# Token blocks of x turned by 32x32 VectorE block transposes instead of identity matmuls in the mixing stage

## The edit

The matmuls with the identity, the ScalarE copy of their result and the identity itself are gone. VectorE writes `xt` straight from `xT`: for each block of 128 tokens 16 transposes, each of 32 partitions by 3 x 32 elements, from one group of 32 partitions to another. They stand after `turn` of the block before and ahead of its `z_split`; at the end of a batch those for the next batch's second block stand between `turn` and the second half's `u_rests`. Theta takes banks 7 and 0 in turn, so its wait on `t_frac` goes one block further back. VectorE's four calls of `mix` are written out one after the other, where the second and third had been a loop. GpSimd's wait for `tok_out` becomes one for `x_turned`.

```diff
-        TH, TOK = ps[:, 7], ps[:, 0]
+        TH = (ps[:, 7], ps[:, 0])
...
 @block.gpsimd
-                    pool.wait_ge(tok_out, PRIME + t + 1)
+                    pool.wait_ge(x_turned, PRIME + t + 1)
...
 @block.scalar
-            def turn_x(b, s):
-                t, r = b * NS + s, s % 2
-                act.wait_ge(tok_prod, t + 1)
-                act.wait_ge(zi_full, back(PRIME, t, 1))
-                copy(xt[:, r], TOK[:, 0:DM]).then_inc(tok_out, 1)
...
             def turn(b, s):
-                turn_x(b, s)
                 turn_waves(b, s)
                 turn_highs(b, s)
...
 @block.vector
+            def x_turn(b, s):
+                t, r = b * NS + s, s % 2
+                at = b * S + s * P
+                dve.wait_ge(zi_full, back(PRIME, t, 1))
+                for i in range(0, P, 32):
+                    for j in range(0, P, 32):
+                        to = xt[j:j + 32, r, :].rearrange("p (k d) -> p k d", d=P)[:, :, i:i + 32]
+                        last = nc.vector.transpose(to, xT[i:i + 32, :, at + j:at + j + 32])
+                last.then_inc(x_turned, 1)
...
             def mix(b, first, last):
                 for s in range(1, NS):
                     if first:
                         wtok_rests(s)
                     turn(b, s)
+                    if s < NS - 1:
+                        x_turn(b, s + 1)
+                    elif not last:
+                        x_turn(b + 1, 0)
                     z_split(b, s)
...
                     u_add(b, 1, d)
                 if not last:
                     turn(b + 1, 0)
+                    x_turn(b + 1, 1)
                 for d in range(KX):
                     u_rests(b, 1, d)
...
+            x_turn(0, 0)
             turn(0, 0)
+            x_turn(0, 1)
             z_split(0, 0)
-            mix(0, True, False)
-            with dve.Fori(1, B - 1) as b:
-                mix(b, False, False)
-            mix(B - 1, False, True)
+            dve.wait_ge(o_out, PRIME + B * 6)
+            for b in range(B):
+                mix(b, b == 0, b == B - 1)
...
 @block.tensor
             def theta(b, s):
...
-                pe.wait_ge(tok_out, PRIME + t)
+                pe.wait_ge(t_frac, back(PRIME, t, 1))
                 for k in range(KX):
-                    tok = TOK[:, k * P:k * P + P]
-                    mm(tok, xs[:, LO, k, rows], identr[:], start=True, stop=False)
-                    last = mm(tok, xs[:, HI, k, rows], identr[:], start=False, stop=True)
-                last.then_inc(tok_prod, 1)
-                pe.wait_ge(t_frac, PRIME + t)
-                for k in range(KX):
-                    last = three(mm, TH[:, 0:DM], lambda a: xs[:, a, k, rows], lambda a: wth(a, k),
+                    last = three(mm, TH[s % 2][:, 0:DM], lambda a: xs[:, a, k, rows], lambda a: wth(a, k),
                                  k == 0, k == KX - 1)
                 last.then_inc(th_prod, 1)
```

More of the change, by code:

```diff
@@ L1140, in dense @@
         r1 = m.sb("ln_r1", [P, NS])
-        identf = m.sb("identf2", [P, P])
-        identr = m.sb("identr", [P, P], F32R)
         quarter = m.sb("quarter", [P, 1])
@@ L1214, in dense @@
         o_prod, o_out = m.sem("o_prod"), m.sem("o_out")
-        id_step, id_ready = m.sem("mix_id_step"), m.sem("id_ready")
-        th_prod, tok_prod, tok_out = m.sem("th_prod"), m.sem("tok_prod"), m.sem("tok_out")
+        quarter_made = m.sem("quarter_made")
+        th_prod, x_turned = m.sem("th_prod"), m.sem("x_turned")
         t_round, t_whole, t_frac, t_abs = (m.sem(n) for n in ("t_round", "t_whole", "t_frac", "t_abs"))
@@ L1247, in _ @@
             for primed in (vn_rest, g_out, g_rest, sp_prod, o_prod, v_out, uT_out, g_bias, o_out,
-                           c_prod, zi_full, z_used, z_rest, c_out, tok_out, t_frac, *stored):
+                           c_prod, zi_full, z_used, z_rest, c_out, x_turned, t_frac, *stored):
                 sp.sem_inc(primed, PRIME)
@@ L1297, in _ @@
             pool.wait_ge(att.x_out, NU)
[L1298 to L1302, removed]
+            nc.gpsimd.memset(quarter[:], float(np.float32(np.pi / 2))).then_inc(quarter_made, 1)
             for i in range(3):
@@ L1325, in x_split @@
             def x_split(b, sem, n):
-                settle(act, id_step, 3)
+                settle(act, quarter_made, 1)
                 act.wait_ge(sem, n)
@@ L1393, in mlp @@
                         wsp_highs(s - 2)
-                if first:
-                    act.wait_ge(id_step, 3)
-                    copy(identr[:], identf[:]).then_inc(id_ready, 1)
                 for i, (d, h) in enumerate(halves):
@@ L1421, in mlp @@
                 for i, (j, h) in enumerate(outs):
-                    if last and i == KX:
-                        turn_x(0, 0)
                     if last and i == KX + 1:
                         turn_waves(0, 0)
-                    settle(act, id_step, 3)
+                    settle(act, quarter_made, 1)
                     act.wait_ge(o_prod, PRIME + b * 6 + i + 1)
@@ L1495, in mlp @@
                         nc.vector.bn_aggr(mv[:, s - 1], stats[:, s - 1]).then_inc(small, 1)
-                settle(dve, id_step, 3)
+                settle(dve, quarter_made, 1)
                 dve.wait_ge(v_stat, b * NS + NS)
@@ L1537, in mlp @@
                         wtok_rests(0)
+            def x_turn(b, s):
[7 more added lines that the diff above has]
+                last.then_inc(x_turned, 1)
             def turn(b, s):
-                t, r = b * NS + s, s % 2
+                t, r, th = b * NS + s, s % 2, TH[s % 2][:, 0:DM]
                 dve.wait_ge(z_rest, back(PRIME, 2 * t, 2))
                 dve.wait_ge(th_prod, t + 1)
-                ts(ta[:, r], TH[:, 0:DM], TURN, MAGIC, ALU.mult, ALU.add).then_inc(t_round, 1)
+                ts(ta[:, r], th, TURN, MAGIC, ALU.mult, ALU.add).then_inc(t_round, 1)
                 dve.wait_ge(t_round, t + 1)
@@ L1547, in turn @@
                 dve.wait_ge(t_whole, t + 1)
-                stt(out=tf[:, r], in0=TH[:, 0:DM], scalar=TURN, in1=ta[:, r], op0=ALU.mult, op1=ALU.subtract)\
+                stt(out=tf[:, r], in0=th, scalar=TURN, in1=ta[:, r], op0=ALU.mult, op1=ALU.subtract)\
                     .then_inc(t_frac, 1)
@@ L1625, in theta @@
                 if s == 0:
-                    pe.wait_ge(id_ready, 1)
                     pe.wait_ge(x_rest, (b + B) * KX)
-                pe.wait_ge(tok_out, PRIME + t)
+                pe.wait_ge(t_frac, back(PRIME, t, 1))
                 for k in range(KX):
-                    tok = TOK[:, k * P:k * P + P]
-                    mm(tok, xs[:, LO, k, rows], identr[:], start=True, stop=False)
-                    last = mm(tok, xs[:, HI, k, rows], identr[:], start=False, stop=True)
-                last.then_inc(tok_prod, 1)
-                pe.wait_ge(t_frac, PRIME + t)
-                for k in range(KX):
-                    last = three(mm, TH[:, 0:DM], lambda a: xs[:, a, k, rows], lambda a: wth(a, k),
+                    last = three(mm, TH[s % 2][:, 0:DM], lambda a: xs[:, a, k, rows], lambda a: wth(a, k),
                                  k == 0, k == KX - 1)
```

## What the kernel has to compute

```python
def _moe2_ref(x, w_theta, w_tok_r, w_tok_i, w_ch) -> np.ndarray:
    theta = x @ w_theta
    cos_t, sin_t = (np.cos(theta), np.sin(theta))
    zr = x * cos_t
    zi = x * sin_t
    yr = np.einsum('ts,bsd->btd', w_tok_r, zr)
    yi = np.einsum('ts,bsd->btd', w_tok_i, zi)
    y = yr + yi
    u = x + y
    return (u + np.maximum(u @ w_ch, 0.0)).astype(np.float32)

def reference(**kwargs):
    ...
    attn_out = _attn_ref(**attn_kwargs)
    B, H, S, D = attn_out.shape
    x = np.ascontiguousarray(attn_out.transpose(0, 2, 1, 3)).reshape(B, S, H * D)
    x = _moe_ref(x=x, **moe_kwargs)
    return _moe2_ref(x=x, **moe2_kwargs)
```

## The kernel as it stood

| | |
|---|---|
| median of 3 runs | 866.55 us (866.36 to 869.33) |
| the profiled execution, its own time | 864.72 us |
| its span in the profile | 863.0 us |
| mean granted TensorE clock | 0.992 |
| TensorE busy | 803.3 us (93%) |
| VectorE busy | 573.1 us (66%) |
| ScalarE busy | 458.8 us (53%) |
| GpSimd busy | 330.7 us (38%) |

### Profiler output for the unedited kernel

How to read it: one execution, slowest core, us unless ns; L and a number is a source line. 1 busy time by engine, 2 the same in 40 slices (tenths; PEclk the granted TensorE clock), 3 DMA queues, 4 the chain that set the end, 5 groups by cost and what they waited for, 6 DMA issues and landing times.

```text
span 863.0 us, 28592 instructions
## 1 busy us (share of the span) xinstructions
PE 803.3 (93%) x12288; PEld 744.7 (86%) x12288; DVE 573.1 (66%) x1068; ACT 458.8 (53%) x881; POOL 330.7 (38%) x390
## 2 busy tenths in 40 slices
PE   2588999999999998899999999999999999999998
PEld 1467788878778786689999999999999999999997
DVE  5678999999999998658256256266356646537444
ACT  6758888888888786454243242252444324234221
POOL 8868788898787853051000000000121221222120
PEclk9979999999999999999999999999999999999999
DMA  8113121111211101110000000010500100100101
GB/s 296 57 54 115 55 57 52 56 48 57 59 44 56 35 22 56 79 57 1 1 1 1 0 0 0 1 48 17 211 1 1 55 1 1 55 0 0 55 1 55
DMA packets 21668, 38.04 MB, mean 44 GB/s; under 512 B 1841, under 2 KB 15665, under 8 KB 21553
## 3 DMA queue, kind: packets, MB, share of 16 engines
q1 hardware_dynamic: 21552, 36.35, 13.0%
HBM read 31.56 MB, written 4.72 MB: 42 GB/s over the span
## 4 chain that ended last, share of the span: by engine, by line
PE 61%; DVE 21%; ACT 7%; issue 7%; POOL 2%; DMA 1%; DVEq 0%; ACTq 0%; POOLq 0%
PE dense_ps L1114 17%; PE dense_ps L1116 17%; PE dense_ps L1115 17%; DVE w_more L697 6%; DVE t L701 5%; DVE state_pair L742 3%; ACT t L481 1%; DVE state L733 1%; DVE yf L746 1%; DVE ul_pair L726 1%; ACT ul_pair L481 1%; PE extra_ps L916 1%; PE front_ps L854 1%; PE z_ps L895 1%; PE z_ps L898 1%
## 5 line engine op out<-in xcount | busy, mean ns | idle before, releaser
L1316 POOL TENSOR_TENSOR vn_f<-vn_f 128x384 f32<-128x384 f32 x24 | 24.5, 1021 | 393.6 <-ACT vn_f L1361 393.6
L1114 PE MATMUL dense_ps<-w_spatial_pair,vn_pair 128*128 128x384 f32 x336 | 112.2, 334 | 0.0
L1115 PE MATMUL dense_ps<-w_spatial_pair,vn_pair 128*128 128x384 f32 x336 | 112.2, 334 | 0.0
L1116 PE MATMUL dense_ps<-w_spatial_pair,vn_pair 128*128 128x384 f32 x336 | 112.2, 334 | 0.0
L697 DVE TENSOR_TENSOR w_more<-t_ps,ident_band_lower 64x256 f16<-64x256 f32 x192 | 79.9, 416 | 3.2 <-PE t_ps L877 0.6
L1557 DVE TENSOR_TENSOR vn_pair<-vn_f,vn_pair 128x384 fp32r<-128x384 f32 x48 | 31.5, 658 | 58.8 <-ACT vn_pair L1323 58.8
L701 DVE STREAM_TRANSPOSE t<-z 128x512 f16<-128x512 f16 x96 | 64.9, 694 | 4.9 <-ACT z L481 4.9
L1114 PEld LDWEIGHTS dense_ps<-w_spatial_pair,vn_pair 128*128 128x128 f32 x336 | 63.1, 188 | 0.0
L1115 PEld LDWEIGHTS dense_ps<-w_spatial_pair,vn_pair 128*128 128x128 f32 x336 | 63.1, 188 | 0.0
L1116 PEld LDWEIGHTS dense_ps<-w_spatial_pair,vn_pair 128*128 128x128 f32 x336 | 63.1, 188 | 0.0
L481 ACT ACTIVATE z<-z_ps 128x256 f16<-128x256 f32 x120 | 44.8, 381 | 28.5 <-PE z_ps L898 28.0
(11 more groups left out here) (229 smaller groups left out, 2567.8 us busy)
## 6 DMA issues: line engine op xcount, KB each, us to landing
qT_in<-in_q SPq DMA_DIRECT2D x24, 256.0 KB, 2.7
k_in<-in_k SPq DMA_DIRECT2D x24, 192.0 KB, 2.4
v_in<-in_v SPq DMA_DIRECT2D x24, 192.0 KB, 2.4
outT<-g_f SPq DMA_DIRECT2D x6, 576.0 KB, 3.1
w_spatial_f<-in_w_spT SPq DMA_DIRECT2D x3, 768.0 KB, 6.1
w_in_f<-in_k SPq DMA_DIRECT2D x3, 576.0 KB, 7.4
x_f<-in_k SPq DMA_DIRECT2D x3, 576.0 KB, 9.5
w_in_f<-in_w_in SPq DMA_DIRECT2D x1, 1536.0 KB, 8.4
```

The costliest lines, as they stand in the source:

```text
L1114: mm(out, lhs(LO), rhs(HI), start=first, stop=False)
L1115: mm(out, lhs(HI), rhs(LO), start=False, stop=False)
L1116: return mm(out, lhs(HI), rhs(HI), start=False, stop=last)
```

## Timing with the edit

Slower: a run takes 1.8% more time than it did.

With the change the kernel takes 882.19 us (median of four runs, 880.95 to 886.19) against 866.45 us before; the ratio is 1.0182, 95% interval 1.0141 to 1.0222. It is slower by 15.7 us, clear of noise, where 861 us, a gain, was forecast, and lies outside the range. The profiled execution took 881.2 us, its span is 879.5 us.

The account below looks back on a forecast made before the run. The prediction took TensorE to bound the mixing stage. It took 14.9 us off, gave back 9 us at batch ends and 1 us in the first batch, net about 5 us: 861 us, range 854 to 869.

Parts of the forecast that it names:

- The removed matmuls: Mixing stage, TensorE: without the six identity matmuls each block loses 0.62 us, so 24 blocks take 14.9 us off the path.
- The size of a set: VectorE, each block: a transpose of 96 elements was put at 0.16 to 0.26 us, all 16 at about 3.2 us.
- Inside the batches: Within a batch most of the transposes fall into VectorE's idle time during the wave work; little reaches TensorE.
- the 1 us for the first batch: First batch, where VectorE also splits weights: it may lose another 1 us.
- The batch ends: At three batch ends the transposes ahead of the second half's u_rests stall TensorE some 3 us, giving back 9 us.
- The other side: Transposes of 0.3 us, slowed by GpSimd: 4.8 us sets, 14 us stalls, late angles, about 875 us; slower 0.10.

## Review

### Why the prediction was wrong

The main cause of the slower time is the VectorE time of the transposes: 16 transposes of 32 partitions x 96 elements took 4.50 us for each of 24 blocks, and VectorE's results then came too late for TensorE. With one transpose of 128x384 in place of the 16 (0.57 us; the turn from partition group to partition group left out) and all else of the change in, the kernel took 859.1 us instead of 882.2 us: 23.1 us hang on it (this kernel is the one with cheap sets below). The parts that can be read come to about 25 us: TensorE's waits at the batch ends for the splits that feed the channel products (13.1 against 3.7 us), its waits for the splits of the waves (x times cosine and sine), which feed the token products (9.8 against 3.5 us), 7.7 us of lower clock after the batch ends, and an estimated 1.5 us of lower clock in the first batch (ten matmuls that start 0.32 us apart and not 0.17).

- **The removed matmuls.** The prediction took 0.62 us off TensorE per block, 24 times, 14.9 us in all. As TensorE's own time that was sound; that all of it leaves the path that sets the end was not. In the first batch the blocks are 8.5 us apart before the change and 8.55 us with the sets made cheap: a chain of weight copies and splits on ScalarE and VectorE paces them, as long as TensorE's block was. With cheap sets the whole change gained 7.0 us, not 15.
- **The size of a set.** It put 0.16 to 0.26 us on a transpose, from a 128x512 one of 694 ns, and about 3.2 us on a set, which is 0.20 us for one. This term was mis-sized: one lasted 269 ns, they started 0.28 us apart, and a set took 4.50 us. The prediction's own row gave nearly that, 0.16 us fixed and 96 elements at 1.04 ns make 0.26 us and 4.2 us for a set; nothing in it gave a reason to go below. The fixed part is paid by each of the sixteen: a 128x384 transpose took 571 ns and a 128x96 one 253 ns, which makes an estimated 1.10 ns per element and 147 ns fixed. And each of the sixteen used only 32 of the 128 partitions, so that 16 x 96 elements passed in a row instead of 384. The Trainium skill says of the fixed part, on the page VectorE: DVE Perf Modes, section The TRN2 errata, that one large tile pays a fixed latency once and many small tiles pay it each; by its figure of about 150 cycles at 0.96 GHz the fixed part is an estimated 156 ns, and these runs agree with 147 ns.
- **Inside the batches.** The prediction let most of a set fall into VectorE's idle time, and set aside 1 us for the first batch. In the two middle batches it was nearly right: TensorE waits there once each for the splits of the waves, 1.06 us, at the last block. What failed is the 1 us for the first batch: VectorE, which also splits weights there, has no idle time left, the blocks are 9.2 us apart instead of 8.5 us, TensorE waits 7.7 us in five pieces, and 8.3 us were lost by the time that the second half of its channel products began, the first long wait at a batch end included. Sets of ten transposes, 2.69 us long, left 3.5 us of such waits, and so did the one wide transpose.
- **The batch ends.** The place was right: the set between the angle work and the second half's splits makes TensorE wait at three ends. The size was 3 us each; 4.2 to 4.3 us were measured. With that one set moved ahead of the first add of the batch end, the kernel took 871.3 us, 10.9 us less.
- **What the sum lacked.** It had no price for what follows a long wait. The granted clock was 0.50 (1.2 GHz) from 748 to 754 us after the 4.30 us wait. With 24 unread matmuls put into that wait at each of three ends, the clock stayed at 1.00 and the kernel took 874.5 us, 7.7 us less although it did more. The Trainium skill, page TensorE: Matmul & The Clock Gate, Part 1, has the gate pass half or all of the clock pulses according to how busy TensorE has recently been; the windows of this trace agree, with 0.50 and 1.00.
- **The sum with measured terms.** 14.9 us off TensorE, against 12.8 us of waits at three batch ends, 9.0 us more of waits for the splits of the waves, 7.7 us of clock at the ends and 1.5 us in the first batch: an estimated 16 us slower, where 15.7 us were measured. What the first batch did not give back of the 14.9 us stands among these waits.
- **The set's size gave the direction.** With ten transposes to a set, 2.69 us, the kernel took 863.6 us (ratio 0.9978, 0.9955 to 1.0001), no longer slower than before. That is still above the 861 us that was predicted for a longer set of 3.2 us, because the prediction counted all of the 14.9 us as gained; with cheap sets 7.0 us were.
- **The other side.** The prediction did name this outcome, sets of 4.8 us, 14 us of stalls and late angles, with 875 us, and gave slower a chance of 0.10. Its reason of a GpSimd that holds the transposes up was not what happened: beside GpSimd's multiplications at 744 to 746 us they lasted 0.27 us as elsewhere. It had no price for the lower clock either, 7.7 us at the batch ends.

Left open: of the 14.9 us that the matmuls took on TensorE, the kernel with cheap sets gained 7.0 us. In its trace the first batch gained nothing (the second half of its channel products began at 675.16 us, before at 675.18 us), and each later batch gained some 2 us, with about 2.0 us lost at each batch end to the same splits. That accounts for the missing 8 us, but no run took these two away, so it is argued from the trace, not shown. Why sixteen narrow transposes cost more than their elements was not taken apart by a run either.

### What to carry to other kernels

Price work that moves to another engine by the number of its operations: a fixed part that looks small beside one wide operation (an estimated 147 of 571 ns) is more than half of the cost of sixteen narrow ones (16 x 147 ns of 4.50 us). Where a row gives a bound for one operation, as 0.26 us here, put the bound into the sum unless a row says less. Then place the work in that engine's program against the next thing that TensorE waits for, batch ends and the first batch (with its extra weight work) separately, since idle time on average says nothing there. And price a wait of TensorE of several microseconds higher than its length, since here matmuls started at half the rate for some 6 us after it.

### What the runs showed of the hardware

- The narrow transposes did not overlap: 16 of 32x96 in a row took 4.50 us, 0.28 us from start to start, though one lasts 269 ns. Two of 128x96 in a row did: they started 195 ns apart and lasted 253 ns in the mean. Three adds of 128x384 in a row took 1.48 us, less than three times their 0.55 us. What makes the difference was not tested.
- How long one transpose lasts hung little on the number of partitions: in the mean 253 ns for 128x96 and 270 ns for 32x96, in the same run.
- Waits of TensorE and the clock after them, one execution of each kernel: after 4.2 to 4.3 us it fell each of three times, after 2.69 us in the first batch of the change too. With ten transposes to a set it fell after waits of 2.06, 2.37 and 2.49 us and stayed up after another of 2.49 us; with the wide transpose it stayed up after 2.04 us. So the length of the wait alone did not decide.
- VectorE's splits were slower beside GpSimd: the three `u_rests` at a batch end took 1.50 us when the set of 16 had pushed them behind GpSimd's two multiplications, and 2.31 us in the kernel before, when they ran beside them.
